# Two neighbouring tiles of one expert share one first product of 256 columns in layer 1

**Profiler page.** How to read it: one execution, slowest core, us unless ns; L and a number is a source line. 1 busy time by engine, 2 the same in 40 slices (tenths; PEclk the granted TensorE clock), 3 DMA queues, 4 the chain that set the end, 5 groups by cost and what they waited for, 6 DMA issues and landing times.

```text
span 377.2 us, 10452 instructions
## 1 busy us (share of the span) xinstructions
PE 354.8 (94%) x3314; PEld 345.2 (92%) x3315; DVE 205.8 (55%) x538; ACT 140.1 (37%) x296; POOL 163.6 (43%) x291
## 2 busy tenths in 40 slices
PE   8699999898999999999999998799999999999990
PEld 8588888897999999999999997699999999999990
DVE  4967777695787555555555584845114455155110
ACT  5356666705452222222112252215225545255210
POOL 5798885154355322233333361526334443345311
PEclk9999999989999999999999999999999999999996
DMA  7988986259997011111111501088279996691100
GB/s 243 413 306 255 399 320 226 55 136 394 387 400 263 28 42 42 42 42 42 42 42 42 210 19 34 9 284 307 65 255 340 348 347 200 219 339 48 31 21 17
DMA packets 31472, 68.41 MB, mean 181 GB/s; under 512 B 5525, under 2 KB 21188, under 8 KB 31312
## 3 DMA queue, kind: packets, MB, share of 16 engines
q1 hardware_dynamic: 27696, 57.76, 42.9%
q0 software_dynamic: 3744, 10.23, 8.4%
HBM read 59.15 MB, written 10.14 MB: 184 GB/s over the span
## 4 chain that ended last, share of the span: by engine, by line
PE 82%; DMA 4%; POOL 3%; DVE 3%; issue 1%; SPq 1%; ACT 1%; POOLq 0%; ACTq 0%; DVEq 0%
PE p_h L1277 37%; PE p_o L1299 29%; DMA w_sb<-in_moe_w 4%; PE p_y L1168 2%; PE p_sc L1183 2%; PE p_xt L1254 2%; PE p_y L1155 2%; PE p_o L1105 2%; PE p_x L1144 1%; PE p_tab L1144 1%; SPq L499 1%; PE p_kv L1134 1%; POOL sc L563 1%; POOL prod L556 1%; POOL prod L554 1%
## 5 line engine op out<-in xcount | busy, mean ns | idle before, releaser
L1277 PE MATMUL p_h<-xT,w_sb 128*128 128x128 f32 x1296 | 149.4, 275 | 2.7 <-DMA w_sb<-in_moe_w 1.7
L1277 PEld LDWEIGHTS p_h<-xT,w_sb 128*128 128x128 f32 x1296 | 148.4, 192 | 3.3 <-DMA w_sb<-in_moe_w 2.0
L1037 DVE SCALAR_TENSOR_TENSOR h_lo<-p_h,h_hi 128x512 fp32r<-128x512 f32 x54 | 37.4, 692 | 78.7 <-ACT h_hi L795 77.6
L1054 DVE CUSTOM_DVE_ANT_0 lg_prod<-y_row,wg_all 128x384 f32<-128x384 f32 x112 | 55.7, 554 | 41.1 <-ACT y_row L805 41.0
L1299 PE MATMUL p_o<-w_hi,h_hi 128*128 x216 | 75.1, 348 | 0.0
L795 ACT ACTIVATE h_hi<-p_h 128x512 fp32r<-128x512 f32 x54 | 32.3, 598 | 113.1 <-PE p_h L1277 113.1
L1299 PE MATMUL p_o<-w_hi,h_lo 128*128 x216 | 72.6, 336 | 0.0
L1299 PE MATMUL p_o<-w_lo,h_hi 128*128 x216 | 72.5, 336 | 0.0
L597 POOL TENSOR_TENSOR dst_mark<-zeros 128x1 f32<-128x1 f32 x54 | 13.3, 246 | 107.2 <-DVE y_row L1054 70.1
L881 DVE TENSOR_TENSOR w_lo<-w_raw,w_hi 128x1024 fp32r<-128x1024 f32 x36 | 42.0, 1220 | 8.2 <-ACT w_hi L687 8.2
L1299 PEld LDWEIGHTS p_o<-w_lo,h_hi 128*128 128x128 f32 x216 | 40.8, 189 | 0.0
(11 more groups left out here) (189 smaller groups left out, 379.4 us busy)
## 6 DMA issues: line engine op xcount, KB each, us to landing
w_raw<-in_moe_w SPq DMA_DIRECT2D x12, 1536.0 KB, 10.4
w_sb<-in_moe_w SPq DMA_DIRECT2D x12, 1536.0 KB, 8.6
nat<-in_rkv SPq DMA_DIRECT2D x11, 576.0 KB, 8.0
krT<-in_kr_by_dim SPq DMA_DIRECT2D x12, 512.0 KB, 7.3
x_rows<-x_rows SPq DMA_DIRECT2D x12, 192.0 KB, 2.4
out<-zeros SPq DMA_DIRECT2D x1, 2304.0 KB, 15.9
wg_all<-in_moe_w_gate_by_expert SPq DMA_DIRECT2D x1, 1536.0 KB, 7.0
xg<-x_rows,src_now POOLq DMA_INDIRECT x27, 4.2
```

Source lines behind the costliest of these rows:

```text
L1037: stt(h_lo[:, at, :], p_h[n][:, :, :], 0.0, h_hi[:, at, :].bitcast(F32), ALU.max, ALU.subtract).then_inc(h_ready[layer], 1)
L1054: last = nv.tensor_tensor_reduce(out=lg_prod[:, n, :], in0=y_row[par][:, 0:DM], in1=wg2_all[:, e, :], op0=ALU.mult, op1=ALU.add, scale=1.0 ...
L1277: last = mm(p_h[half][:, f, :], w1_sb[place][:, c, col:col + P], xT[:, c, :], start=(c == 0), stop=(c == DC - 1))
```

**Starting point.**

| what | value |
|---|---|
| time, median of 3 runs | 377.91 us (377.22 to 378.37) |
| the profiled execution: its own time, and its span | 378.95 us, 377.2 us |
| PE busy, share of the span | 354.8 us, 94% |
| DVE, ACT, POOL busy | 205.8, 140.1, 163.6 us |
| first product, L1277 | 149.4 us busy, 1296 records |
| PE idle ahead of L1277, all of it / ended by the load of w_sb | 2.7 us / 1.7 us |
| chain of waits: PE p_h L1277 / PE p_o L1299 | 37% / 29% of the span |
| xg gather, issue to landing, median | 4.2 us |
| first layer, from the first p_h to the last p_o | 81.6 to about 232 us, 15 tiles |
| second layer, the same | 248.5 to about 367 us, 12 tiles |

**Task.**

```python
logits = x @ w_gate + modality_bias[modality_id]      # layer 1; layer 2 has no bias, and a capacity
e_idx = np.argmax(logits, axis=1)
gate_w = softmax(logits)[np.arange(N), e_idx]
for e in range(E):                                     # x (1536, 384), w1 (8, 384, 1024), w2 (8, 1024, 384)
    mask = e_idx == e
    h = np.maximum(x[mask] @ w1[e], 0.0)
    out[mask] = gate_w[mask, None] * (h @ w2[e])
```

**Change tried.** In the first layer the plan gives every tile two more bits. PAIRED is set at tile j when the tiles j-2 to j+1 all use one expert, j is at least 5, and j+1 is not the last tile; FRESH marks the first such pair of a row. The tiles 0 to 2 are written out ahead of a loop of two tiles per turn, whose turn is either two single tiles (this code stands first) or one pair. A pair's first product takes the 256 columns of both tiles at once, in three float32r passes over split parts of w1 (w1_hi, w1_lo) and x (xT_hi, xT_lo), in four quarters instead of two halves. The split of w1 is made once for a row of pairs, by ScalarE and VectorE during the two single tiles ahead of it. The second product of a pair is made tile by tile, as before. GpSimd makes both gathers of a turn ahead of its two scatters. The second layer keeps its way of working.

```diff
+    FQ = FC // 4
+    SPLIT, PAIRED, FRESH, NUMBER = 1, 2, 4, 3
+    CODES = (2 * E << NUMBER) + 7
...
+        w1_hi = sb("w1_hi", [P, DC, F], F32R)
+        w1_lo = sb("w1_lo", [P, DC, F], F32R)
...
-        h_hi = sb("h_hi", [P, FC, T], F32R)
-        h_lo = sb("h_lo", [P, FC, T], F32R)
+        xT_hi = sb("xT_hi", [P, DC, 2 * T], F32R)
+        xT_lo = sb("xT_lo", [P, DC, 2 * T], F32R)
+        h_hi = sb("h_hi", [P, FC, 2 * T], F32R)
+        h_lo = sb("h_lo", [P, FC, 2 * T], F32R)
...
+        p_x2 = [p_xt, p_sm]
+        p_o2 = [p_o, p_rk]
+        p_hq = [t[:, :, :].rearrange("p f t -> p (f t)").rearrange("p (f t) -> p f t", t=2 * T) for t in p_h]
...
+        def paired_tiles(eng, tile, pair, before=None, code_next=None):
...
+            tile(0, 0, 0, what)
+            tile(0, 1, 1, code_of(1))
+            tile(0, 2, 0, code_of(2))
+            count = eng.snap(last + 1, min_val=1, max_val=NSLOT)
+            with eng.Fori(1, NSLOT // 2) as i:
+                with eng.If(2 * i + 1 < count):
+                    j = 2 * i + 1
+                    what = code_of(j)
+                    with eng.If((what & PAIRED) < 1):
+                        tile(0, j, 1, what, 1)
+                        with eng.If(j + 1 < count):
+                            tile(0, j + 1, 0, code_of(j + 1), 2)
+                    with eng.If((what & PAIRED) > 0):
+                        pair(j, 1, what)
...
+                def scatter_behind(j, par):
+                    wait_pos(pool, dst_copied[0], 3 * j)
+                    wait_pos(pool, rows_sent[0], 16 * j)
+                    scatter(0, j, par)
+                gather(0, 2, 0)
+                pool.wait_ge(gates_known, 1)
+                pool.wait_ge(x2_zeroed, 16)
+                for j in range(1, 3):
+                    gather(0, j + 2, j % 2)
+                    scatter_behind(j - 1, 1 - j % 2)
+                with pool.Fori(1, NSLOT // 2) as i:
+                    with pool.If(2 * i + 1 < count):
+                        j = 2 * i + 1
+                        gather(0, j + 2, 1)
+                        gather(0, j + 3, 0)
+                        scatter_behind(j - 1, 0)
+                        with pool.If(j + 1 < count):
+                            scatter_behind(j, 1)
+                return last
...
+            def turn_x_high(j, half):
+                act.wait_ge(x_turned[0], j + 1)
+                copy(xT_hi[:, :, half * T:(half + 1) * T], p_x2[half][:, 0:DM].rearrange("p (c t) -> p c t", t=T))\
+                    .then_inc(xT_ready[0], 1)
...
+            def w1_pieces(code_ahead, pieces):
+                with act.If((code_ahead & FRESH) > 0):
+                    g = act.snap(code_ahead >> NUMBER, min_val=0, max_val=2 * E)
+                    for place in range(2):
+                        with act.If((g & 1) > 0 if place else (g & 1) < 1):
+                            act.wait_ge(w1_loaded[place], 16 * ((g >> 1) + 1))
+                            for c in pieces:
+                                copy(w1_hi[:, c, :], w1_sb[place][:, c, :]).then_inc(w1_high, 1)
...
+            def scaled_rows(layer, j, par, half):
+                act.wait_ge(y2_made[layer], j + 1)
+                wait_pos(act, rows_sent[layer], 16 * (j - 1))
+                sa.activation(y_row[par][:, 0:DM], p_o2[half][:, 0:DM], ACT.Copy, scale=gate_slot[layer][:, bass.ds(j, 1)])\
+                    .then_inc(y_scaled[layer], 1)
...
-                    sa.activation(h_hi[:, n * FH:(n + 1) * FH, :], p_h[n][:, :, :], ACT.Relu).then_inc(h_high[layer], 1)
...
+                if of_two == 2:
+                    with act.If((ahead & PAIRED) < 1):
+                        turn_x(layer, j + 1)
+                    with act.If((ahead & PAIRED) > 0):
+                        for half in range(2):
+                            turn_x_high(j + 1 + half, half)
+                        w1_pieces(ahead, [2])
+                else:
+                    turn_x(layer, j + 1)
...
+                if of_two == 1:
+                    w1_pieces(ahead, [0, 1])
...
+                scaled_rows(layer, j, par, 0)
...
+            def pair(j, par, what):
+                ahead = load_code(act, 0, j + 2)
+                for q in range(4):
+                    act.wait_ge(h_made[0], 2 * j + q + 1)
+                    sa.activation(h_hi[:, q * FQ:(q + 1) * FQ, :], p_hq[q % 2][:, :, :], ACT.Relu).then_inc(h_high[0], 1)
+                with act.If((ahead & PAIRED) < 1):
+                    turn_x(0, j + 2)
+                with act.If((ahead & PAIRED) > 0):
+                    for half in range(2):
+                        turn_x_high(j + 2 + half, half)
+                for half in range(2):
+                    scaled_rows(0, j + half, par if half == 0 else 1 - par, half)
...
-                stt(code[layer][:, :], enum[:, :], 2.0, split[:, :], ALU.mult, ALU.add)
+                bits = split
+                if layer == 0:
+                    ts(inside[:, 0:NX - 2], iota_p[:, 2:NX], ends[:, E:E + 1], None, ALU.is_lt)
+                    nv.memset(paired[:, :], 0.0)
+                    nv.memset(fresh[:, :], 0.0)
+                    ch.do(tt(two_new[:, 0:NX - 1], enew[:, 0:NX - 1], enew[:, 1:NX], ALU.add))
+                    nv.memset(inside[:, 0:5], 0.0)
+                    ch.do(tt(three_new[:, 1:NX - 2], two_new[:, 1:NX - 2], enew[:, 0:NX - 3], ALU.add))
+                    ch.do(stt(paired[:, 1:NX - 2], three_new[:, 1:NX - 2], 0.0, inside[:, 1:NX - 2], ALU.is_equal, ALU.mult))
+                    ch.step(stt(fresh[:, 2:NX], paired[:, 0:NX - 2], 0.0, paired[:, 2:NX], ALU.is_equal, ALU.mult))
+                    ch.do(stt(bits1[:, :], paired[:, :], float(PAIRED), split[:, :], ALU.mult, ALU.add))
+                    ch.do(stt(bits2[:, :], fresh[:, :], float(FRESH), bits1[:, :], ALU.mult, ALU.add))
+                    bits = bits2
+                stt(code[layer][:, :], enum[:, :], float(1 << NUMBER), bits[:, :], ALU.mult, ALU.add)
                 ts(last_tile[layer][:, :], ends[:, E:E + 1], -1.0, None, ALU.add).then_inc(plan_known, 1)
...
+            def w1_low(code_ahead, pieces):
+                with dve.If((code_ahead & FRESH) > 0):
+                    n = dve.snap(splits, min_val=0, max_val=2 * E)
+                    g = dve.snap(code_ahead >> NUMBER, min_val=0, max_val=2 * E)
+                    for place in range(2):
+                        with dve.If((g & 1) > 0 if place else (g & 1) < 1):
+                            for c in pieces:
+                                dve.wait_ge(w1_high, DC * n + c + 1)
+                                tt(w1_lo[:, c, :], w1_sb[place][:, c, :], w1_hi[:, c, :].bitcast(F32), ALU.subtract)\
+                                    .then_inc(w1_ready, 1)
+                    if DC - 1 in pieces:
+                        dve.reg_mov(splits, n + 1)
...
+            def xT_low(j, half):
+                dve.wait_ge(xT_ready[0], j + 1)
+                at = slice(half * T, (half + 1) * T)
+                tt(xT_lo[:, :, at], p_x2[half][:, 0:DM].rearrange("p (c t) -> p c t", t=T),
+                   xT_hi[:, :, at].bitcast(F32), ALU.subtract).then_inc(xT_split, 1)
...
+                if of_two == 2:
+                    with dve.If((ahead & PAIRED) > 0):
+                        for half in range(2):
+                            xT_low(j + 1 + half, half)
+                        w1_low(ahead, [2])
+                with dve.If((what & SPLIT) > 0):
                     by_place(dve, what, split_low)
+                if of_two == 1:
+                    w1_low(ahead, [0, 1])
...
+            def pair(j, par, what):
+                ahead = load_code(dve, 0, j + 2)
+                for q in range(4):
+                    if q < 2:
+                        row_logits(j - 1, 1 - par, q)
+                    dve.wait_ge(h_high[0], 2 * j + q + 1)
+                    at = slice(q * FQ, (q + 1) * FQ)
+                    stt(h_lo[:, at, :], p_hq[q % 2][:, :, :], 0.0, h_hi[:, at, :].bitcast(F32),
+                        ALU.max, ALU.subtract).then_inc(h_ready[0], 1)
+                with dve.If((ahead & PAIRED) > 0):
+                    for half in range(2):
+                        xT_low(j + 2 + half, half)
+                for half in range(2):
+                    row_logits(j, par, half)
...
-            def turn_x(layer, j, par):
+            def turn_x(layer, j, par, half=0):
                 pe.wait_ge(x_gathered[par][layer], 16 * ((j >> 1) + 1))
-                wait_pos(pe, xT_ready[layer], j)
+                wait_pos(pe, xT_ready[layer], j - half)
                 for c in range(DC):
-                    last = turn(p_xt[:, c * T:(c + 1) * T], xg[par][:, c * P:(c + 1) * P], ident[:, :])
+                    last = turn(p_x2[half][:, c * T:(c + 1) * T], xg[par][:, c * P:(c + 1) * P], ident[:, :])
                 last.then_inc(x_turned[layer], 1)
...
+            def product(layer, j, half, g, groups):
```

(129 more changed lines are left out.)

**Estimate beforehand.** TensorE was taken to set the pace where the change acts, its products and turnings following without a gap. Gain 9.5 - 0.8 - 0.4 = 8.3 us gave 369.6 us, range 367 to 375.

**Effect.** New time over old: 0.992, so faster.

The changed kernel took 374.73 us (median of 8 runs, 373.3 to 376.71) against 378.05 us for the kernel before in the same rounds: 3.3 us faster, ratio 0.992 with a 95% interval of 0.9894 to 0.9946, so 2.0 to 4.0 us. The forecast was 369.6 us, with a range of 367 to 375.

A forecast was written before the change was run, and what follows sets the result against it.

The forecast's parts named there:

- jumps over the longer loop: Over the longer loop body, jumps could cost something each turn; no row priced this, so the range leaned upward.
- the number of pairs: First layer: experts read as beginning at tiles 0, 1, 2 and 13, giving four pairs, tiles 5 to 12.
- the price of the product: First product of a pair: 72 float32r products at 116 ns, 8.35 us against 10.72 us, gaining 2.37 us a pair.
- The rival: Pair's first product: weight changes, not columns, set the 174 ns; 12.5 us a pair, kernel 385 us; slower had chance 0.13.
- 0.8 us given back inside the pairs: In the four pairs, waits for the second quarter's h_lo and late gathers were taken as 0.2 us a pair.
- The step: The prediction for the whole kernel: 369.6 us, with chances 0.8 for faster, 0.07 same, 0.13 slower.
- the sum: Whole kernel: 9.5 us gained by four pairs, less 0.8 and 0.4 us, leaving 8.3 us.
- 0.4 us for everything else: Before tile 1: some 2 us of plan steps delay tile 0, mostly hidden by w1's load until 93.9 us.

**Why the prediction was right in direction and wrong in size.**

The main cause of the outcome: the pairs do what they are for, but inside them TensorE waits 3.1 us for what other engines deliver, where I had allowed 0.8 us. In the traces the span fell by 4.1 us where 8.3 us were forecast. Of the missing 4.2 us, 2.3 are these waits; 0.9 are missing from the gain of the pairs without them, mostly the price of the paired product; and 1.05 lie in the stages outside the pairs, which took 1.45 us more where 0.4 were allowed. The measured medians differ by 3.3 us; the other 0.8 us lie in where the two profiled executions stand among the runs of their kernels, and were not located.

The measured 374.73 us lie inside the range of 367 to 375 us in part by luck: its upper side had been left for jumps over the longer loop, and most of the shortfall came from elsewhere.

- **Right: the number of pairs.** That the eight tiles 5 to 12 belong to one expert was read from where VectorE splits w2. The trace has 288 records of paired products, 72 for each of four pairs.
- **Right, with a small error: the price of the product.** I scaled the 174 ns of a 384-column product to 116 ns for 256 columns. The records start every 118 ns, so four pairs cost 0.7 us more than forecast. The rival, that the change of weights sets the 174 ns, would have meant 12.5 us a pair; the traces show 8.5 us.
- **Wrong in size: 0.8 us given back inside the pairs.** The step named both waits, the gather that stands behind a scatter and the second quarter's h_lo that stands behind logits, and sized them at 0.2 us a pair. The four pairs took 73.28 us. With one gather issued a turn earlier they took 71.5 us, with half of the logits moved behind the second quarter 71.69 us, and with both moves 70.20 us, with no wait for another engine left in them. So the waits cost 3.1 us in the traces; in measured time both moves brought the kernel from 374.73 to 372.62 us. Against 78.83 us for the same eight tiles before, the pairs gained 5.55 us with these waits and 8.6 us without them; the sum, 9.5 less 0.8 us, had said 8.7.
- **Wrong: 0.4 us for everything else.** The step let the longer plan vanish behind tile 1's load of w1, and left jumps and the longer loop without a price. In the trace of the changed kernel the stages outside the pairs took 1.45 us more than before: 0.53 ahead of tile 1, 0.90 at the switch between the layers, and little elsewhere. With the pair bit never set, the changed kernel took 381.04 us, 3.2 us (2.1 to 4.2) over the kernel before; in its trace 1.2 of 2.7 us more lie in the attention stage, at a granted clock of 0.50, and 1.5 us behind it. The plan steps alone, put into the kernel before, cost 1.6 us (0.5 to 2.8). In that trace TensorE idles, the granted clock is 0.50 in tile 0, and its first product takes 7.93 instead of 5.62 us. With the same plan it took 6.49 us in the changed kernel and 5.62 us in the three kernels with a move, where tile 1 began 0.75 us sooner after the attention stage than before. So the slack behind the load was real; what the sum lacked is that TensorE's low clock can fall on tile 0, which it did in three of the six traces with the plan. The changed loop without the plan steps, with no pair, cost 3.1 us (2.2 to 4.0), though its tiles do the same arithmetic.
- **Open: why the changed loop costs that.** The trace of that kernel shows 1.4 us in small gaps at the turns of the loop and at the switch between the layers. Its two instruction queues moved 21 and 15 packets, those of the changed kernel 21 and 16, those of the kernel before 19 and 13. That fetching instructions makes the gaps is a guess; the loop's order, its length and the order of GpSimd's work were not taken apart.

**What to carry to other kernels.**

When the engine that sets the pace is made faster, draw up the timetable of the engines that feed it for one turn, and look for what stands in line behind something late: here a gather behind a scatter behind logits ate 1.8 us of the gain in the trace, and issuing it one turn earlier brought that back. Price the code around a special case by running it with the case switched off: here that run was 3.2 us slower than the kernel before, where 0.4 us had been allowed. Read such a run's trace stage by stage, since part of its cost can lie where the change does nothing. A step that leaves TensorE idle can cost, beside its own time, the time that TensorE then runs at its lower clock: 2.3 us in tile 0 in one trace, nothing in three others.

**What the runs showed of the hardware that was not expected.**

GpSimd's small steps take longer beside some of VectorE's work. In the changed kernel, second pair (start us, us, engine), a logit product of VectorE and then GpSimd:

```profile
154.78 0.55 DVE L1237 CUSTOM_DVE_ANT_0 lg_prod<-y_row,wg_all 128x384 f32<-128x384 f32 x1
```

```profile
154.82 0.56 POOL L644 TENSOR_TENSOR src_mark<-zeros 128x1 f32<-128x1 f32 x1
...
155.58 0.19 POOL L644 TENSOR_TENSOR src_mark<-zeros 128x1 f32<-128x1 f32 x1
155.92 1.37 POOL L659 DMA_INDIRECT xg<-x_rows,src_now  x1
```

An addition of one column takes 0.56 us where its twin takes 0.19 us, and ends as the logit product beside it ends; the gather's issue takes 1.37 us where others take 1.00 us. In the kernel before, from 120 to 212 us, no such mark stood beside a logit product and none took over 0.213 us. Summed over the scatter's issue, two marks and a gather's issue, that is 1.3 us in a pair, on the very path that made the gather late. The Trainium skill, "SBUF — State Buffer", section "SBUF: two separate sides", says that VectorE and GpSimd share one pair of ports which one of them holds for a whole instruction, also for a VectorE operation with two SBUF inputs against a GpSimd operation that reads SBUF. The 0.56 us mark agrees with that.

The same trace tells two kinds of VectorE work apart. Beside the split of w1, which also reads two tensors in SBUF, a mark takes 1.30 us and ends with it; beside h_lo, one input of which lies in PSUM, where TensorE writes its products, it takes 0.19 us:

```profile
131.62 1.24 DVE L1175 TENSOR_TENSOR w_lo<-w_sb,w_hi 128x1024 fp32r<-128x1024 f32 x1 [0.27 <-ACT w_hi L761]
```

```profile
131.60 1.30 POOL L644 TENSOR_TENSOR src_mark<-zeros 128x1 f32<-128x1 f32 x1
```

```profile
157.78 0.68 DVE L1219 SCALAR_TENSOR_TENSOR h_lo<-p_h,h_hi 128x512 fp32r<-128x512 f32 x1
```

```profile
158.10 0.19 POOL L644 TENSOR_TENSOR src_mark<-zeros 128x1 f32<-128x1 f32 x1
```

With half of the logits moved behind the second quarter, the issue of the second pair's first gather, now beside none of them, took 1.01 us and the mark behind it 0.20 us. No run changed the inputs of a VectorE operation alone, so that the port is the cause is not shown.

The time of the attention stage also moved with TensorE's clock at the very start. In the profiled executions of the changed loop alone, of no pairs, and of the moved logits, the granted clock was 0.50 (1.2 GHz) from 9 to 11 us, after TensorE had been busy for 0.56, 0.28 and 0.53 us of the stretch from 5 to 7 us, and the stage ended at 69.4 to 69.6 us. In the other five the clock was 1.00 there and the stage ended at 67.6 to 68.2 us. So single traces are best compared stage by stage.
